# Half-wise hand-over to the down products, and another order of side work at the attention's end and at block ends

## What was changed

The tiles of a unit are squared, gated, split and handed over as (1, 2) and then (0, 3), where it was (2, 3) and then (0, 1). ReLU and gating of tiles 1 to 3 are cut into tiles 1 to 2 and tile 3. A down product begins when the first two tiles are split, with the results of the second half of the tokens, and waits for the other two ahead of the first half. At the attention's end some copies and GpSimd operations change places. In MLP 1's first block weights of unit u + 2 are prepared beside unit u (it was u + 3), and the down weights of step n beside unit n (it was beside down product n - 2). The differences of the next block are made at other steps, and at a block's end two instead of three operands of the next block go ahead of the split. The SyncE queue follows in its order.

```diff
-        HALVES = (slice(2, 4), slice(0, 2))
+        HALVES = (slice(1, 3), slice(0, 4, 3))
+        def prepared_beside(u):
+            ahead = u + 2 if u < PAIRS[0] else u + 3
+            first_mlp = 1 <= u and ahead < PAIRS[0]
+            return ahead if first_mlp or U2 <= ahead < US and prepared_up(ahead) is not None else None
+        def differences_beside(blk, p):
+            if blk == 0:
+                return range(4) if p == 5 else ()
+            at = p - PAIRS[blk // NB] + (4 if blk == NB else 5)
+            return range(2 * at, 2 * at + 2) if 0 <= at < 2 else ()
+        def result(q, n):
+            count = YN if q < Q2 else ON
+            return (n + count // 2) % count
...
# GpSimd
-                at = (2, 3, 0, 1)[j]
+                at = (1, 2, 0, 3)[j]
...
             divide(UNITS - 2, 0, BATCHES - 1, 0)
-            block_sums(2)
             for i in range(1, 5):
                 x_rest(0, i)
             divide(UNITS - 2, 1, BATCHES - 1, 0)
             for i in range(5, OPS):
                 x_rest(0, i)
-            blocks_rest(2)
-            sums_rest(2)
+            block_sums(2)
             divide(UNITS - 1, 0, BATCHES - 1, 1)
             dn_rest(0)
+            blocks_rest(2)
             for kind, n, q in steps():
                 blk, p, pairs = block_of(q)
                 if kind == "up":
                     ends = n == last_unit(blk) and blk + 1 < 2 * NB
-                    if n + 3 < US and prepared_up(n + 3) is not None:
-                        block_sums(prepared_up(n + 3))
+                    ahead = prepared_beside(n)
+                    if ahead is not None and n >= 2:
+                        block_sums(prepared_up(ahead))
                     if ends:
-                        for i in range(3):
+                        for i in range(2):
                             x_rest(blk + 1, i)
                     if n == units_of(q)[-1]:
                         for j in range(4):
                             g_rest(q, j)
                     if ends:
-                        for i in range(3, OPS):
+                        for i in range(2, OPS):
                             x_rest(blk + 1, i)
-                    if n == 1:
+                    if n == 0:
+                        sums_rest(2)
+                        block_sums(3)
                         divide(UNITS - 1, 1, BATCHES - 1, 1)
-                        dn_rest(1)
+                    if 1 <= n < PAIRS[0]:
+                        dn_rest(n)
                     if n == U2 + 1:
                         dn_rest(Q2 + 1)
-                    if n + 3 < US and prepared_up(n + 3) is not None:
-                        blocks_rest(n + 3)
-                        sums_rest(n + 3)
+                    if ahead is not None:
+                        blocks_rest(ahead)
+                        sums_rest(ahead)
                 else:
-                    if n + 2 < QS and prepared_dn(n + 2) is not None and n + 2 != Q2 + 1:
+                    if n + 2 < QS and prepared_dn(n + 2) is not None and n + 2 >= Q2 and n + 2 != Q2 + 1:
                         dn_rest(n + 2)
-                    if blk + 1 < 2 * NB and pairs - 4 <= p <= pairs - 3:
-                        differ(blk + 1, 2 * (p - pairs + 4))
-                        differ(blk + 1, 2 * (p - pairs + 4) + 1)
+                    if blk + 1 < 2 * NB:
+                        for i in differences_beside(blk, p):
+                            differ(blk + 1, i)
...
# TensorE, down(q)
-                pe.wait_ge(g_lo, 4 * q + 4)
+                pe.wait_ge(g_lo, 4 * q + 2)
...
-                    o = y_before(q) + n
+                    o, r = y_before(q) + n, result(q, n)
+                    if r == 0:
+                        pe.wait_ge(g_lo, 4 * q + 4)
...
# ScalarE
             unit(UNITS - 1, 1, lambda h: copy_num(UNITS - 2, h), prepare_ops, prepare_x)
             copy_num(UNITS - 1, 1)
+            x_top(0, 6)
+            copy_num(UNITS - 1, 2)
+            copy_num(UNITS - 1, 3)
             act.wait_ge(kv_done, 2 * UNITS)
             act.wait_ge(q_turned, QB * UNITS)
+            dn_top(0)
             blocks_top(2)
-            copy_num(UNITS - 1, 2)
             sums_top(2)
-            copy_num(UNITS - 1, 3)
-            dn_top(0)
...
-            def relu_rest(u):
-                act.wait_ge(sum_set, 5 * u + 5)
-                nc.scalar.activation(hid[:, u % 3, 1:4, :], hid[:, u % 3, 1:4, :], ACT.Relu).then_inc(relu_set, 1)
+            def relu(u, j):
+                at = (slice(1, 3), slice(3, 4))[j]
+                act.wait_ge(sum_set, 5 * u + 4 + j)
+                nc.scalar.activation(hid[:, u % 3, at, :], hid[:, u % 3, at, :], ACT.Relu).then_inc(relu_set, 1)
...
# VectorE
-                nc.vector.tensor_tensor(hid[:, u % 3, 1:4, :], hid[:, u % 3, 1:4, :], hid[:, (u - 1) % 3, 1:4, :],
+                at = (slice(1, 3), slice(3, 4))[j]
+                nc.vector.tensor_tensor(hid[:, u % 3, at, :], hid[:, u % 3, at, :], hid[:, (u - 1) % 3, at, :],
                                         ALU.mult).then_inc(gated_set, 1)
```

More of the change, by code:

```diff
@@ L481, in load_late @@
                 keep_dn(0)
[L482 to L485, removed]
             sp.dma_start(w_diag[0:D, 0, :], w_phi).then_inc(w_phi_in, 16)
@@ L512, in _ @@
                 blk, p, pairs = block_of(q)
-                if kind == "up" and n + 3 < US:
-                    if prepared_up(n + 3) is None:
+                if kind == "up":
+                    if 1 <= n < PAIRS[0]:
+                        load_rows(n + 1)
+                        keep_dn(n)
+                    ahead = 2 if n == 0 else prepared_beside(n)
+                    if ahead is not None:
+                        if prepared_up(ahead) + 2 < PREP_UP:
+                            load_blocks(prepared_up(ahead) + 2)
+                        keep_up(ahead)
+                    if n + 3 < US and prepared_up(n + 3) is None:
                         load_up(n + 3)
[L516 to L519, removed]
                 elif kind == "down":
@@ L523, in _ @@
                             load_dn(n + 2)
-                        else:
+                        elif n + 2 >= Q2:
                             if prepared_dn(n + 2) + 1 < PREP_DN:
@@ L529, in _ @@
                         for i in range(ON):
+                            r = result(n, i)
                             sp.wait_ge(y_summed, y_before(n) + i + 1)
-                            sp.dma_start(out_dram[blk - NB, i], out_tile(blk - NB, i)).then_inc(out_stored, 16)
+                            sp.dma_start(out_dram[blk - NB, r], out_tile(blk - NB, r)).then_inc(out_stored, 16)
             sp.wait_ge(out_stored, 16 * NB * ON)
@@ L695, in down @@
                             if q < Q2:
-                                g = g_split[:, q % 2, gp, TILE_OF[c, n // KC], :]
-                                mm = nc.tensor.matmul(y_ps[:, o % 3, 0:HALF], dn_w[:, q % 2, wp, c, n % KC * P:(n % KC + 1) * P],
+                                g = g_split[:, q % 2, gp, TILE_OF[c, r // KC], :]
+                                mm = nc.tensor.matmul(y_ps[:, o % 3, 0:HALF], dn_w[:, q % 2, wp, c, r % KC * P:(r % KC + 1) * P],
                                                       g, start=c == 0 and m == 0, stop=c == 1 and m == 2)
                             else:
-                                g = g_split[:, q % 2, wp, TILE_OF[c, n // 3], n % 3 * P:(n % 3 + 1) * P]
+                                g = g_split[:, q % 2, wp, TILE_OF[c, r // 3], r % 3 * P:(r % 3 + 1) * P]
                                 mm = nc.tensor.matmul(y_ps[:, o % 3, :], g, dn_w[:, q % 2, gp, c, :],
@@ L867, in prepare_x @@
                     x_top(0, 3)
+                if not keys and m == 2:
+                    x_top(0, 5)
             def prepare_ops(j):
@@ L898, in square @@
                 at = HALVES[j]
-                if j == 0:
-                    act.wait_ge(relu_set, u + 1)
-                else:
+                act.wait_ge(relu_set, 2 * u + j + 1)
+                if j == 1:
                     act.wait_ge(a_copied, u + 1)
@@ L912, in g_top @@
                 else:
-                    act.wait_ge(gated_set, q - Q2 + 1)
-                    act.wait_ge(a_used, q - Q2 + 1)
+                    act.wait_ge(gated_set, 2 * (q - Q2) + j + 1)
+                    if j == 1:
+                        act.wait_ge(a_used, q - Q2 + 1)
                 nc.scalar.copy(g_split[:, q % 2, 0, at, :], hid[:, u % 3, at, :]).then_inc(g_hi, 1)
@@ L933, in _ @@
                         relu_first(n)
-                        relu_rest(n)
+                        relu(n, 0)
                         square(n, 0)
                         g_top(q, 0)
+                        relu(n, 1)
                         square(n, 1)
@@ L947, in _ @@
                             x_top(blk + 1, i)
-                    if n == 1:
-                        dn_top(1)
+                    if 1 <= n < PAIRS[0]:
+                        dn_top(n)
```

(23 more changed lines are left out.)

## What the kernel has to compute

```python
# attention: 4 batches, 8 heads, 576 positions, head size 64, 128 features
q_p, k_p = phi(q), phi(k)                       # [exp(proj), exp(-proj)]
kv  = einsum('bhsf,bhsd->bhfd', k_p, v);  z = sum(k_p, axis=2)
x   = einsum('bhsf,bhfd->bhsd', q_p, kv) / (einsum('bhsf,bhf->bhs', q_p, z) + 1e-6)
# MLP 1: 2304 tokens, 512 -> 2048 -> 512
x   = maximum(x @ w_in, 0) ** 2 @ w_out
# MLP 2: 512 -> 1536 -> 512
out = (1 / (1 + exp(-(x @ w_gate))) * (x @ w_val)) @ w_out2
```

## Baseline

| what | value |
|---|---|
| median of 3 runs | 1025.7 us (1025.16 to 1028.92) |
| profiled execution, own time | 1025.68 us |
| its span in the profile | 1023.9 us |
| mean granted TensorE clock | 0.992 |
| busy PE (TensorE matmul) | 993.3 us, 97% |
| busy DVE (VectorE) | 581.2 us, 57% |
| busy POOL (GpSimd) | 544.9 us, 53% |
| busy ACT (ScalarE) | 408.5 us, 40% |

### Its profile

The page is one execution under the profiler, slowest core; times in us unless marked ns, Lnnn a source line. Parts: engine busy times, 40 slices in busy tenths (PEclk is TensorE's granted clock), DMA queues, the critical chain, the costliest instruction groups (busy, mean ns, idle before and its releaser), DMA issues.

```text
span 1023.9 us, 15751 instructions
## 1 busy us (share of the span) xinstructions
PE 993.3 (97%) x5856; PEld 961.0 (94%) x5856; DVE 581.2 (57%) x919; ACT 408.5 (40%) x650; POOL 544.9 (53%) x557
## 2 busy tenths in 40 slices
PE   6999999989999999999999989999899999999998
PEld 6999999979999999999999989999799999999997
DVE  5678888945454444554445536555455555555555
ACT  5777777864445242343323622333311112211110
POOL 4733333699988432465316998999921135431111
PEclk9999999999999999999999999999999999999999
DMA  7322224225887354554552725875975655665531
GB/s 201 82 85 69 69 69 138 94 70 218 330 338 294 136 218 155 192 198 175 186 178 91 267 94 204 312 286 225 370 241 198 219 215 200 242 247 205 205 114 62
DMA packets 45217, 191.78 MB, mean 187 GB/s; under 512 B 22241, under 2 KB 24289, under 8 KB 32097
## 3 DMA queue, kind: packets, MB, share of 16 engines
q1 hardware_dynamic: 45072, 190.89, 51.6%
q10 hardware_dynamic: 80, 0.03, 0.0%
HBM read 134.81 MB, written 56.10 MB: 186 GB/s over the span
## 4 chain that ended last, share of the span: by engine, by line
PE 89%; POOL 6%; issue 2%; ACT 1%; DVE 1%; DMA 1%; SPq 1%; POOLq 0%; DVEq 0%
PE y_ps L697 19%; PE ab_ps L676 15%; PE y_ps L701 15%; PE d_ps L676 12%; PE b_ps L676 9%; PE a_ps L676 6%; PE num_ps L599 5%; PE proj_ps L550 4%; PE kv_ps L569 4%; POOL x_ops L348 1%; PE q_tr_ps L581 1%; POOL g_split L325 1%; POOL up_w L309 1%; POOL x L260 1%; PE kv_ps L563 1%
## 5 line engine op out<-in xcount | busy, mean ns | idle before, releaser
L325 POOL TENSOR_TENSOR g_split<-hid,g_split 128x384 fp32r<-128x384 f32 x168 | 165.2, 1017 | 330.3 <-ACT g_split L915 330.3
L1081 DVE TENSOR_TENSOR x<-y_ps,x 128x384 f32<-128x384 f32 (+1 forms) x258 | 155.2, 603 | 140.4 <-PE y_ps L697 91.1
L697 PE MATMUL y_ps<-g_split,dn_w 128*128 128x384 f32 x1152 | 206.7, 338 | 8.7 <-issue 8.7
L697 PEld LDWEIGHTS y_ps<-g_split,dn_w 128*128 128x128 f32 x1152 | 202.7, 190 | 10.2 <-issue 10.2
L676 PE MATMUL ab_ps<-x_ops,up_w 128*128 128x384 f32 x900 | 171.7, 336 | 1.6 <-DVE hid L1054 1.6
L676 PEld LDWEIGHTS ab_ps<-x_ops,up_w 128*128 128x128 f32 x900 | 158.2, 188 | 3.4 <-DVE hid L1054 2.3
L701 PE MATMUL y_ps<-dn_w,g_split 128*128 128x512 f32 x648 | 151.8, 393 | 4.1 <-issue 4.1
L701 PEld LDWEIGHTS y_ps<-dn_w,g_split 128*128 128x128 f32 x648 | 122.4, 189 | 29.7 <-issue 4.5
L676 PE MATMUL d_ps<-x_ops,up_w 128*128 128x384 f32 x720 | 144.1, 334 | 0.0
L676 PEld LDWEIGHTS d_ps<-x_ops,up_w 128*128 128x128 f32 x720 | 126.5, 188 | 0.0
L915 ACT CAST g_split<-hid 128x768 fp32r<-128x768 f32 x84 | 68.4, 834 | 106.2 <-DVE hid L1087 96.0
(11 more groups left out here) (68 smaller groups left out, 1219.1 us busy)
## 6 DMA issues: line engine op xcount, KB each, us to landing
up_w<-up_kept SPq DMA_DIRECT2D x40, 1792.0 KB, 7.4
up_kept<-up_w SPq DMA_DIRECT2D x20, 1792.0 KB, 8.8
dn_w<-dn_kept SPq DMA_DIRECT2D x28, 1024.0 KB, 4.8
dn_kept<-dn_w SPq DMA_DIRECT2D x14, 1024.0 KB, 8.7
d_raw<-w_out SPq DMA_DIRECT2D x14, 512.0 KB, 6.1
q_in<-q_t SPq DMA_DIRECT2D x8, 576.0 KB, 4.0
out<-x SPq DMA_DIRECT2D x18, 256.0 KB, 6.2
v_one<-v_n SPq DMA_DIRECT2D x32, 128.0 KB, 3.4
```

Source lines behind the costliest of these rows:

```text
L325: nc.gpsimd.tensor_tensor(g_split[:, q % 2, 1, at, :], hid[:, u % 3, at, :], g_split[:, q % 2, 0, at, :].bitcast(F32), ALU.subtract).then_ ...
L697: mm = nc.tensor.matmul(y_ps[:, o % 3, 0:HALF], dn_w[:, q % 2, wp, c, n % KC * P:(n % KC + 1) * P], g, start=c == 0 and m == 0, stop=c == ...
L1081: nc.vector.tensor_tensor(to, of, to, ALU.add).then_inc(y_summed, 1)
```

## Measured

The edit saved 0.74% of the run time.

The changed kernel took 1020.83 us (median of 16 runs, 1016.58 to 1024.61), the kernel before 1027.68 (16 runs, 1025.03 to 1029.44): a ratio of 0.9926, 95% interval 0.991 to 0.9943, so about 7 us or 0.7% less. The times of the changed kernel do not lie around their median: seven are between 1016.58 and 1017.82 and nine between 1020.76 and 1024.61.

The account below looks back on a forecast made before the run. The prediction took TensorE to bound the kernel, idling almost only in waits on GpSimd's in-order queue. Its terms, attention's end -5, blocks 2 and 3 -11, block 0 +11, summed to -5 us: 1020.0 us, range 1012 to 1028.

Parts of the forecast that it names:

- the loss at block 0's end: End of block 0: last down weights ready near 348 us, TensorE's wait rising from 1.86 to about 13, 11 us lost.
- the gain at the attention's end: Attention's end: earlier numerators' copies, weight sums behind unit 0's split and an earlier last division give about 5 us back.
- the gain at the ends of blocks 2 and 3: Last down products of blocks 2 and 3: waits of 4.7 and 4.1 us nearly all covered, with restarts 11 us back.
- the two measures of the forecast: Ends of blocks 2 and 3: one operand left behind the split, and starting after half of it, about 2 us each.
- the half-wise start: Ends of blocks 2 and 3: the down product starts after half of the split, covering about 2 us of each wait.
- The strongest way to end slower: Nothing back at the attention's end, and later down weights of units 1 and 2 stall TensorE by 6 us: 1032; slower 0.07.

## Looking back

### Why the prediction was right

1020.0 us was forecast and 1020.83 measured. Of the three terms the loss at block 0's end was nearly exact, the gain at the attention's end too small and the gain at the ends of blocks 2 and 3 too large. That the number came so close is in part luck: it was counted from 1025.7, where the kernel before has a median of 1027.68 over 16 runs, and the changed kernel's times form two groups, around 1016.9 and around 1022.8, that the forecast did not know of.

The main cause of the outcome is that most of what the change won was given back at one place. At the end of block 0 the last down weights are split on GpSimd (it makes what their rounding left over) behind the split of the hidden tiles and five operands of the next block, and TensorE waited 13.0 us for them, where its wait there was 1.86. With that one weight split moved ahead of the five operands, on ScalarE and GpSimd, the wait fell to 3.47 us and the kernel took 1006.55 us, 2.0% less than before, where the change as it is gains 0.7%. The gains are 7.4 us at the end of the attention, 1.4 between blocks 0 and 2, 6.4 at the end of block 2 and 0.7 at the end of block 3, read from the starts of the same instructions; the loss at block 0's end is 11.1.

Point by point:

- End of block 0, forecast 11 us lost by a wait of about 13: 13.0 and 11.1 were measured. Adding up the passes in GpSimd's queue, with durations of the kernel before, was enough, because GpSimd runs there almost without a gap (its rows from 310.56 to 340.64 us follow each other).
- Attention's end, forecast 5 us back: 7.4 came. Waits shrank from 7.3 to 1.9 us, which is the 5 that was meant; most of the rest is 12 matmuls that took 3.67 us behind a wait of 2.84, at a granted clock of 0.60, and take 2.19 now. With the old order of copies and weights put back, the waits for the copies were 4.4 us again and block 0's last product began 4.7 us later.
- Ends of blocks 2 and 3, forecast 11 us back by one operand fewer ahead of the split and the start after half of it: 6.4 + 0.7 = 7.1 in the profiled execution. This is the step that was mis-sized, and its reasons were partly incomplete. At block 2 the amount was about right (4.7 of wait and a product of 9.95 us, where 8.48 is the time without a wait), but the forecast did not count that the differences of the next block are made earlier there, and these alone cover that end: with the down product waiting for the whole split, no wait came back; with that and three operands ahead of the split, none either; with that and the differences late again, 1.74 us did. Whether the two measures of the forecast would have done without them stays open. At block 3 one operand was worth 1.8 us of waiting, near the 2 that were said, and the 2.0 us that the half-wise start was to cover are shown by no run to be covered by it. A wait of 3.3 us took the old one's place there, since GpSimd's passes held up the gating on VectorE (5.93 us, where the shortest take 0.96), and VectorE's sums, for which TensorE waits, came late. With no operand ahead of the split at that end, and so with GpSimd soon idle, the gating took 2.50 us, the wait was gone and the kernel took 1015.73.

The excess at the attention's end (2.4), the 1.4 us between the blocks, which the forecast did not have, and the shortfall at the ends of blocks 2 and 3 (3.9) nearly cancel: the sum was -5 and the two profiled executions differ by 4.8 us of span. That is luck, not method.

The strongest way to end slower that was named, late down weights of units 1 and 2, did not happen: no wait on down weights stands in the trace but the one at block 0's end. With the down product waiting for the whole split again, the kernel had the same ratio to the kernel before as the change has (0.9926 both, the intervals 0.9904 to 0.9949 and 0.991 to 0.9943). So the earlier start of the down product, which gives the change its name, cannot be told from nothing by the time. The tile order and the cut of ReLU and gating that go with it were not run by themselves.

### What to carry to other kernels

When work is moved in an in-order queue, write down for every consumer what now stands ahead of it, also at the last step of a loop, where other work joins: a weight split that is harmless beside seven units stood behind five operands beside the eighth. Passes on a busy queue can be added up from durations of the trace before, and that gave the wait to 0.2 us (13.2 added up, 13.0 measured). A wait that is removed gives back its slow restart as well, where it had one. Before calling an engine with half its time free unaffected, see whether its instructions read memory that a busy neighbour reads too.

### What the runs showed of the hardware

VectorE's gating of 128 x 768 elements (the product of gate and value), which has two operands in SBUF, took 0.96 us where GpSimd stood idle (at 726.07, in the run with the wait for the whole split), and took 5.93, 5.99 and 6.37 us in three executions in which GpSimd ran passes on SBUF back to back; it ended 0.8 us after the last of them. In between, GpSimd's passes kept their 1.0 us each. A busy GpSimd does not always hold it up: at the same place it took 1.50 and 1.34 us in the runs with the late differences and with three operands, with GpSimd as busy, again ending 0.8 us after the end of a pass, and there two of GpSimd's passes took 2.71 us, where two others take 2.0. So the same overlap also goes the other way: in the kernel before, a gating of 1152 columns took 1.93 us at 725.73, and two of GpSimd's passes took 3.12. VectorE's additions that read one operand from PSUM never took more than 0.69 us in the changed kernel's trace.

The Trainium skill, on its page "SBUF — State Buffer", section "SBUF: two separate sides", says that VectorE and GpSimd share a pair of ports by an exclusive lock, held for the whole instruction, and that whoever starts first blocks the other; it counts VectorE instructions with two SBUF inputs, against a GpSimd instruction that reads SBUF, among those that need it. The traces agree with the blocking (5.93 us against 0.96). They also show that VectorE can miss the ends of several GpSimd instructions in a row: the gating of 5.93 us in the changed kernel missed the ends of five passes and got through behind the sixth. Likely this is what makes the two groups of times, whose medians lie 5.9 us apart.

Behind the wait of 13.0 us, 48 matmuls took 10.03 us, and behind one of 1.86 us 10.15; 8.48 is the time without a wait. Yet behind one of 1.74 us (differences late) they took 8.58, at a granted clock of 1.00, and behind one of 12.96 us (three operands) 11.12. So the price of a restart cannot be read off the length of the wait: a wait near 1.8 us cost 0.1 us in one execution and 1.7 in another. In the stretch that holds the long wait the granted clock was 0.85 (window, length, busy time of each engine, then PEclk, DMA share, GB/s), a mean of the two levels, 1.2 and 2.4 GHz:

```profile
310.00:355.00 45.00, 32.00 (x177) 31.68 (x176) 15.62 (x28) 11.40 (x16) 30.64 (x31) 0.85 0.59 228
```
